# Norms of the first keys from summed squares, and a new order of the start, in a delta-rule attention with two MoE layers

**Trace summary.** How to read it: one execution, slowest core, us unless ns; L and a number is a source line. 1 busy time by engine, 2 the same in 40 slices (tenths; PEclk the granted TensorE clock), 3 DMA queues, 4 the chain that set the end, 5 groups by cost and what they waited for, 6 DMA issues and landing times.

```text
span 798.6 us, 28740 instructions
## 1 busy us (share of the span) xinstructions
PE 764.0 (96%) x12073; PEld 697.9 (87%) x12073; DVE 565.0 (71%) x1503; ACT 358.6 (45%) x1024; POOL 121.6 (15%) x287
## 2 busy tenths in 40 slices
PE   5968999999999999999999999999999999999996
PEld 3546888999899999899999999999999989999996
DVE  7989888868588786787877788644424467777772
ACT  3723533525335253454434435353443555556551
POOL 1000000001010010101001010010102125545563
PEclk9988999999999999999999999999999999999998
DMA  8772121222211223113130211311005336767711
GB/s 283 223 252 69 29 75 49 76 82 68 78 47 61 75 69 101 42 51 93 56 108 23 68 49 43 94 36 55 23 23 198 115 125 198 218 224 237 222 30 32
DMA packets 48094, 79.82 MB, mean 100 GB/s; under 512 B 5788, under 2 KB 35666, under 8 KB 47968
## 3 DMA queue, kind: packets, MB, share of 16 engines
q1 hardware_dynamic: 44544, 73.07, 28.2%
q0 software_dynamic: 3424, 4.93, 2.2%
HBM read 66.55 MB, written 12.80 MB: 99 GB/s over the span
## 4 chain that ended last, share of the span: by engine, by line
issue 72%; DMA 13%; POOL 9%; PE 3%; POOLq 1%; SPq 1%; ACT 0%
DMA id_table<-token,slot 6%; DMA out<-kv_t,ids_all 5%; POOL idle L707 3%; PE psum L1024 2%; POOL kq_t L762 2%; POOL id_table L752 2%; POOL out L788 1%; POOL kq_t L814 1%; DMA id_table<-x_sb 1%; DMA early_x<-moe_w_out 1%; DMA early_x<-moe_w_in 1%; SPq L571 1%; PE psum L1025 1%; POOLq L784 0%; DMA kd<-kq 0%
## 5 line engine op out<-in xcount | busy, mean ns | idle before, releaser
L1051 PE MATMUL psum<-xt_hi,w_hi 128*128 128x256 f32 (+1 forms) x768 | 223.1, 291 | 4.2 <-DVE h_lo L1608 1.9
L1052 PE MATMUL psum<-xt_lo,w_hi 128*128 128x256 f32 (+1 forms) x768 | 215.4, 280 | 0.0
L1053 PE MATMUL psum<-xt_hi,w_lo 128*128 128x256 f32 (+1 forms) x768 | 215.0, 280 | 0.0
L1227 ACT ACTIVATE h_raw<-psum 128x256 f32<-128x256 f32 x192 | 73.7, 384 | 309.8 <-PE psum L1053 308.0
L1478 DVE TENSOR_TENSOR h_lo<-h_raw,h_hi 128x256 fp32r<-128x256 f32 x192 | 81.4, 424 | 147.9 <-ACT h_hi L1228 147.2
L1051 PEld LDWEIGHTS psum<-xt_hi,w_hi 128*128 128x128 f32 x768 | 145.1, 189 | 12.3 <-DVE h_lo L1608 3.8
L1053 PEld LDWEIGHTS psum<-xt_hi,w_lo 128*128 128x128 f32 x768 | 146.0, 190 | 0.0
L1052 PEld LDWEIGHTS psum<-xt_lo,w_hi 128*128 128x128 f32 x768 | 145.3, 189 | 0.0
L1075 PE MATMUL psum<-w_hi,h_hi 128*128 128x394 f32 x384 | 138.2, 360 | 1.1 <-DVE h_lo L1478 1.1
L1077 PE MATMUL psum<-w_hi,h_lo 128*128 128x394 f32 x384 | 131.0, 341 | 0.0
L1076 PE MATMUL psum<-w_lo,h_hi 128*128 128x394 f32 x384 | 131.0, 341 | 0.0
(11 more groups left out here) (188 smaller groups left out, 1080.3 us busy)
## 6 DMA issues: line engine op xcount, KB each, us to landing
kq_t<-kq SPq DMA_DIRECT2D x24, 512.0 KB, 3.3
bp<-moe_w SPq DMA_DIRECT2D x24, 512.0 KB, 4.8
kv_t<-kv SPq DMA_DIRECT2D x24, 384.0 KB, 3.1
bp<-moe_w SPq DMA_DIRECT2D x24, 384.0 KB, 4.9
kd<-kq SPq DMA_DIRECT2D x20, 256.0 KB, 3.4
x_table<-x_sb SPq DMA_DIRECT2D x13, 392.0 KB, 3.1
out<-x_sb SPq DMA_DIRECT2D x12, 384.0 KB, 3.6
dg<-moe_w SPq DMA_DIRECT2D x8, 384.0 KB, 4.1
```

The source lines that it names most:

```text
L1051: m(out, hi, x_hi, start=first, stop=False)
L1052: m(out, hi, x_lo, start=False, stop=False)
L1053: return m(out, lo, x_hi, start=False, stop=last)
L1227: a_.activation(h_raw[i % 2][:, :], up_ps[i % 2][:, 0:G2], ACT.Silu)
```

**Old kernel.**

| | before |
|---|---|
| time, median of 3 runs | 800.71 us (800.24 to 802.08) |
| the profiled execution | 800.43 us, span 798.6 us |
| PE busy | 764.0 us (96%) |
| DVE busy | 565.0 us (71%) |
| ACT busy | 358.6 us (45%) |
| POOL busy | 121.6 us (15%) |

**Task.**

```
k_n = k / (norm(k) + 1e-6)
for t in range(S):
    y[t]  = q[t] @ state
    v_old = state^T k_n[t]
    state = state + beta[t] * outer(k_n[t], v[t] - v_old)
x = silu(x @ w_in) @ w_out          # weights split into high and low fp32r parts in the kernel
x = x + gate * relu(x @ w1[e]) @ w2[e]   # for tokens with x @ w_skip > 0
```

**Patch.** The squares of the raw keys of the first four steps are formed by ScalarE (`key_squares`), summed over the two heads' rows by TensorE with a 128x2 table of zeros and ones, `head_of`, into bank 7, and copied to `nsq` by ScalarE. `squares(0, n)` on VectorE goes. Keys and values of the first two steps are scaled by ScalarE (`first_scales`, one instruction for each head) behind its weight pieces. In `schedule`, `turn(0)` comes behind the norms, `gram(0, 1)` ahead of the weight pieces, `begin(0)` ahead of all weight pieces, and `gram(1, a)` and `mask(1, a)` go into the inversion at steps 10 and 18. `gram(1, 0)` uses banks 6 and 7.

```diff
+        head_of = sb("head_of", [P, 2])
...
-        GRAM_BANK = {(0, 1): 6, (1, 0): 2, (1, 1): 6, (2, 0): 2, (2, 1): 2, (3, 0): 2}
+        GRAM_BANK = {(0, 1): 6, (1, 0): 6, (1, 1): 6, (2, 0): 2, (2, 1): 2, (3, 0): 2}
...
+        ksq = [bp[1][:, 2 * n:2 * n + 2, :].rearrange("p a c -> p (a c)").rearrange("p (h c) -> p h c", h=HP) for n in range(4)]
+        nsq_ps = psum[:, 7, 0:LN]
...
+        FIRST_GRAM_AT = [10, 18]
...
             for n in range(4):
                 s["diag"](0, n)
+                s["key_squares"](n)
             for e in range(2):
                 s["evict"](0, 1, e)
-            for n in range(2):
-                s["squares"](0, n)
-            for n in range(2):
-                s["weights"](n)
-            s["turn"](0)
             for n in range(3):
                 s["norms"](0, n)
-            s["gram"](0, 0)
-            s["mask"](0, 0)
-            for n in range(2, 4):
-                s["weights"](n)
+            s["turn"](0)
             s["spread"](0)
             s["begin"](0)
-            s["scales"](0)
-            s["gram"](0, 1)
-            s["mask"](0, 1)
-            s["scales"](1)
+            for a in range(2):
+                s["gram"](0, a)
+                s["mask"](0, a)
+            for n in range(4):
+                s["weights"](n)
             for k in range(1, Q - 1):
                 s["lanes"](0, k)
                 if k % 2 and 4 + k // 2 < WP:
                     s["weights"](4 + k // 2)
...
-                if k == Q - 5:
-                    for a in range(2):
-                        s["gram"](1, a)
+                if k in FIRST_GRAM_AT:
+                    a = FIRST_GRAM_AT.index(k)
+                    s["gram"](1, a)
+                if k - 1 in FIRST_GRAM_AT:
+                    a = FIRST_GRAM_AT.index(k - 1)
+                    s["mask"](1, a)
             s["turn_back"](0)
+            for t in range(2):
+                s["first_scales"](t)
             for k in range(2):
                 s["rows"](k)
-            for a in range(2):
-                s["mask"](1, a)
...
+            def key_squares(n):            # TensorE
+                if n == 0:
+                    pe.wait_ge(heads_told, 1)
+                    pe.wait_ge(zeros_ready, 1)
+                pe.wait_ge(keys_squared, n + 1)
+                for hp in range(HP):
+                    for q in range(TURN):
+                        x = 2 * (HP * n + hp)
+                        last = m(nsq_ps[Q * q:Q * q + Q, x:x + 2], ksq[n][:, hp, key_block(q ^ hp)], head_of[:, :], start=True, stop=True)
+                if n == 3:
+                    last.then_inc(nsq_done, 1)
...
+                if t == 0 and a == 1:
+                    pe.wait_ge(sq_done, 1)
                 if t == 1:
-                    if a == 0:
-                        pe.wait_ge(w_split, WP)
-                    else:
-                        pe.wait_ge(bp_ready, H)
+                    pe.wait_ge(bp_ready, H + HP * a)
...
+            def key_squares(n):            # ScalarE
+                act.wait_ge(kd_in[n], 16)
+                a_.activation(ksq[n], kd_of(n), ACT.Square).then_inc(keys_squared, 1)
+                if n == 3:
+                    act.wait_ge(nsq_done, 1)
+                    cp(nsq[:, :], nsq_ps).then_inc(sq_done, 1)
+
+            def first_scales(t):
+                act.wait_ge(norm_step, NORM)
+                act.wait_ge(kv_in[t % NB], 16)
+                for a, by in ((0, gamma[0]), (1, norm[0])):
+                    for h in range(H):
+                        x = kv_t[t % NB][:, a, D * h:D * h + D]
+                        last = cp(x, x, scale=by[:, lane(t, h):lane(t, h) + 1])
+                last.then_inc(kv_scaled, 1)
...
+            for a in range(2):
+                for e in range(2):
+                    last = d.memset(head_of[DP * a:DP * a + DP, e:e + 1], float(a == e))
+            last.then_inc(heads_told, 1)
```

More of the change, by code:

```diff
@@ L254, in program @@
         mask_step = sem("mask_step")
+        heads_told, keys_squared, nsq_done = map(sem, ("heads_told", "keys_squared", "nsq_done"))
         zeros_ready = sem("zeros_ready")
@@ L326, in program @@
         SLOTS = 32
+        NORM = 17
         def solved_rows(p, u, hp, b):
@@ L530, in steps @@
             names = [name for name, _ in CHAIN.values()]
-            names += ["mask", "diag", "evict", "squares", "norms", "spread", "begin", "scales", "gram", "turn", "lanes", "turn_back", "weights", "up", "lo", "down",
+            names += ["key_squares", "first_scales", "mask", "diag", "evict", "squares", "norms", "spread", "begin", "scales", "gram", "turn", "lanes", "turn_back", "weights", "up", "lo", "down",
                       "queries", "outputs", "rows", "scores", "first", "split", "x2", "choose", "rank", "place"]
@@ L733, in other_consts @@
                 last.then_inc(tables_ready, 1)
-            def turn(g):
-                if g == 0:
+            def key_squares(n):
+                if n == 0:
                     other_consts()
@@ L777, in first @@
                     gather_rows(ids_in, xg_in, rows_moved)
-            schedule(steps(turn=turn, place=place, first=first))
+            schedule(steps(key_squares=key_squares, place=place, first=first))
             hold(rows_moved, 32)
@@ L1121, in place @@
                     last.then_inc(xgt_ps[b], 1)
-            schedule(steps(first=first, place=place, diag=diag, gram=gram, read=read, solve=solve, carry=carry, update=update, outputs=outputs, weights=weights,
+            schedule(steps(first=first, place=place, diag=diag, key_squares=key_squares, gram=gram, read=read, solve=solve, carry=carry, update=update, outputs=outputs, weights=weights,
                            queries=queries, up=up, down=down, rows=rows, scores=turn_scores, rank=rank_of))
@@ L1264, in split_first @@
                 split(0, 0, x)
-            schedule(steps(begin=begin, solve=solve, keep=keep, weights=weights, up=up, x2=x2, scores=split_scores, split=split_first))
+            schedule(steps(key_squares=key_squares, first_scales=first_scales, begin=begin, solve=solve, keep=keep, weights=weights, up=up, x2=x2, scores=split_scores, split=split_first))
             act.wait_ge(y_ready, 1)
@@ L1343, in squares @@
                     dve.wait_ge(diag_out, diag_count(g, 1))
-                    after(dve, xt_blk_ready, g)
+                    dve.wait_ge(xt_blk_ready, g)
                     d.tensor_tensor(inv[:, :, :], dg[:, :, :], ident_in[:, :].unsqueeze(1).to_broadcast([P, LN, Q]),
@@ L1347, in squares @@
                 else:
-                    dve.wait_ge(sq_done, 2 * g + 1)
+                    dve.wait_ge(sq_done, 2 * g)
                     d.tensor_reduce(nsq[:, :], inv[:, :, :], AX.X, ALU.add).then_inc(sq_done, 1)
-            NORM = 17
             NORM_PART = (0, 5, 12)
@@ L1363, in norms @@
                 if part == 0:
-                    dve.wait_ge(sq_done, 2 * g + 2)
+                    dve.wait_ge(sq_done, 2 * g + 1)
                 if part == 2 and g == 0:
```

**After the run.** Run time went up by 2.0%.

The changed kernel took 817.89 us (median of 6 runs, 814.43 to 819.83), the kernel before 801.39 us beside it (6 runs, 800.24 to 803.58): slower, ratio 1.0198, 95% interval 1.018 to 1.0217, or 16.5 us. The forecast was 810.0 us with a range up to 813.5. The direction was right; the measured time is 7.9 us above the forecast and 4.4 us above the end of its range.

A forecast was written before the change was run, and what follows sets the result against it. The prediction took the start, up to the first attention step, as the bound: late weight pieces on TensorE and VectorE's waits put the first carry near 66.2 us against 56.7, 9.5 us lost, giving 810.0 us, range 805.5 to 813.5.

The forecast's parts named there:

- the 14 weight pieces start late: Start of kernel: ScalarE's copy of low to inv precedes all weight pieces; TensorE gets its first near 21.4 us, not 11.65.
- plus about 0.5 us for the new squares on ScalarE and TensorE: Before the copy to inv: new squares add about 0.5 us to its start, forecast near 19.3 us.
- the forecast's 4.0 us of saving: Ahead of the copy to inv: 2.4 us of squares gone, 1.6 us of masks moved behind it.
- Keep their length within 1.5 us: TensorE from first weight piece: 35.3 us of work keeps its length within 1.5 us; last diagonal product ends near 55.2 us.
- the first stop at the masks of the second step: VectorE's masks wait for key products queued between weight pieces: about 13 us, near 30 to 43 us.
- the forecast's 66.2: First carry starts near 66.2 us against 56.7, some 2 us after the inverse near 64.3: 9.5 us lost.
- Behind it nothing has slack: After the first carry: TensorE is over 95% busy, so the 9.5 us lost there stay lost.
- The rival: If weight pieces do not hold VectorE up, its chain shortens 5.1 us, 3.2 reaching first carry: 797.5 us; chance faster 0.07.

**Why the prediction was right in direction and wrong in size.**

The forecast added up three things. The first weight piece reaches TensorE at 21.4 us instead of 11.65, because the copy to `inv` now stands ahead of it; the block of work that follows on TensorE keeps its 35.3 us; and VectorE, which waits for products queued between the pieces, comes to the first carry (the first products that take a solved block on to the next one) 9.5 us late.

Main cause, foreseen: the 14 weight pieces start late. The change puts ScalarE's copy of `low` to `inv` ahead of all of them, and TensorE, which is nearly full with these pieces (34.1 us busy in the 36.0 us from the first of them, 34.0 in 35.3 before), ends 17 us later (last diagonal product at 63.8 us, 46.9 before). With the new order alone, all else as before, the kernel took 811.48 us beside 801.64, ratio 1.0127 (1.0083 to 1.0171); with the pieces put back at their old places in the full change it took 808.46 us instead of 817.89. So 9 to 10 of the 16.5 us are this.

The step that failed was the term "plus about 0.5 us for the new squares on ScalarE and TensorE". No working stands behind it and no run shows it; it is small even by the sums' own work: each batch of 32 takes 0.60 us on TensorE, and there are four. Above all it took TensorE's instructions to be there when its operands are. In the trace TensorE stands 2.46 and 5.19 us in the middle of the diagonal products with "issue" as the reason (it waits for nothing that the profile shows), where the kernel before has 1.20 us: 6.45 us more. The eviction came at 17.38 us, where 10.45 us before and the 0.5 make 10.95, and the copy to `inv` came at 25.76 us instead of 19.3; from the eviction to the copy the forecast's 4.0 us of saving were there. Of the 6.45 us, 5.19 are the second wait, which every profile with the sums has and the kernel before has not; the rest is a longer first wait, which ranged from 0.99 to 3.83 us over the profiles whatever the kernel.

The forecast booked the new norms as a gain of 1.9 us (2.4 less 0.5). With the norms alone moved, the kernel took 805.97 us beside 801.21, 4.8 us more; with them alone put back in the full change, 814.27 us, 3.6 less. Holding back the loads of weights, keys and values until the sums were done cut the second wait from 5.19 to 1.62 us and the time to 813.23 us; in the changed kernel the DMA engines were 95% busy or more from 10 to 16 us, and the packet of the instruction queue behind which TensorE went on started only at 14.71 us (see the last section). Of those 4.7 us of time, some 2.65 were gained by the first weight piece, the others behind it.

The second step that failed is the length of TensorE's block. "Keep their length within 1.5 us" was right, 36.0 us against 35.3, but the forecast ended the block at 55.2 us by taking the 1.5 us off without a reason, and 21.4 and 35.3 make 56.7. The measured end, 63.8 us, is 8.6 us later: 6.4 from the late start, 1.5 that did not come off, and 0.7 by which the block grew. One thing in it was not counted: the ninth piece's load came late, and ScalarE waited 2.75 us for it (1.49 in the kernel before), TensorE 1.69 us behind it (0.45 before).

The same slip is in the first stop at the masks of the second step, forecast "near 30 to 43 us". It ran from 36.25 to 52.35 us, 6.3 us later at its start and 9.4 at its end. The 43 us leave TensorE about 21 us for its first nine pieces; they took 23.7 us, and in the kernel before 24.6 us, with 1.2 us of key products between them. So the stop was 3 us too short by the rows of the kernel before, and the late load of the ninth piece is no more than a part of that. The first carry came at 75.08 us, 8.9 us behind the forecast's 66.2: 6.4 from the late start and most of the rest from this.

That this stop is a symptom was tested: with the key products and masks back at their old place the kernel took 814.31 us, and VectorE waited 16.07 us at the next thing that needs TensorE. The early products cost something of their own all the same, 804.36 us beside 801.64 with them alone (ratio 1.0039, 1.0013 to 1.0064).

The scalings gave nothing. Alone on ScalarE they took 2 us off VectorE and gave 800.63 us, ratio 0.9988 (0.9964 to 1.0012), no measurable difference: VectorE waited longer for the last diagonal product, 3.06 us instead of 1.56.

The four parts measured alone (new order, new norms, early key products, scalings) add up to +1.27, +0.71, +0.39 and -0.12%, 2.25% in all, beside 1.98% (1.80 to 2.17) for the whole change; since each has an interval of some 0.2 to 0.4% to either side, they account for it.

"Behind it nothing has slack" held: 18.4 us were lost at the first carry of the profiled execution and 19.6 at its end. That execution is the longest of the six; the medians differ by 16.5 us.

The rival, that VectorE's shorter chain brings the time to 797.5 us, had as its condition that the pieces do not hold VectorE up. They did: VectorE was already waiting 1.56 us for TensorE in the kernel before, and with the scalings gone it only waited longer. (Its 5.1 us are also more than the named pieces of work add up to, two of 1.22 us and four of 0.55, 4.6 in all.) Acting on the wait itself did gain: the kernel before with its last three of four diagonal products moved forward between the weight pieces, which removes the wait, took 798.78 us beside 801.43, ratio 0.9968 (0.9951 to 0.9986). That is support and no proof, since its first carry came only 0.5 us earlier and the rest of the 2.65 us is not explained.

**What to carry to other kernels.**

Before work is taken off an engine, look whether that engine waits for another one further on; if it does, the place to act is the other engine's queue. Here 2 us less work on VectorE gave nothing, and moving three products forward in TensorE's order gave 2.65 us. In a static order, what is put ahead of the first item of a full engine's work can delay all of it: here the new order alone made the first weight piece 13.4 us later (25.08 us, 11.65 before) and the time 9.8 us longer. A long wait shows where an engine meets the late work, not what made it late. And many tiny instructions may cost more than their busy time: the 128 sums, about 2.4 us on TensorE as four batches of 0.60 us, came with a second wait of 5.19 us in the changed kernel, 1.62 us with the loads held back, and the new norms alone made the time 4.8 us longer.

**What the runs showed of the hardware.**

As the author reads these traces, TensorE waits for its own instructions at the two places where "issue" stands as the reason. In the kernel before, in the changed one and with the sums behind the diagonal products, the first wait stood behind 222 or 223 matmuls, and in the latter two a second behind 350: 127 or 128 matmuls with their weight loads later, whatever these were. The second one took 4.09 to 5.19 us in the five profiles with the DMA engines 95% busy or more from 10 to 14 us, and 1.62 us in the one with them 3 to 4% busy; the first ranged from 0.99 to 3.83 us over the profiles.

The records of the DMA queues in the same traces show what each wait ends behind. Each page lists a queue of instruction packets, here of the kernel before and of the changed one:

```profile
q8 instruction: 96, 1.57, 0.9%
q8 instruction: 97, 1.59, 0.8%
```

The kernel before has 12,073 matmuls and as many weight loads with its 96 packets of q8, the changed one 12,201 of each with 97; of the other runs, those with 12,073 matmuls have 96 packets and those with 12,201 have 97. In the changed kernel a packet of q8 starts at 7.62 us and takes 0.96 us, to 8.58 (in the DMA view of 7.62 to 7.63 us it stands alone, at 600.6% of 16 engines' 0.01 us), and TensorE goes on at 10.05 us; the next one starts at 14.71 and takes 0.99, to 15.70 (617.5% in the view of 14.71 to 14.72), and TensorE goes on at 17.07. That is 1.4 to 1.5 us from the end of the packet to the next matmul. With the loads held back the second packet starts at 10.43 and takes 0.96, to 11.39 us (599.4% in the view of 10.43 to 10.44), and TensorE goes on at 12.76, again 1.4 us later. What was longer with the full DMA engines is the time until the packet starts: 4.7 us from the matmul behind the first wait to the start of the second packet in the changed kernel, 1.1 us (9.30 to 10.43) with the loads held back. That such a packet holds TensorE's next instructions is the author's reading of the queue's kind and of these times; no view shows a packet's contents.

The kernel before shows the first wait only. Its second packet of q8 starts at 13.74 us and takes 1.03, to 14.77, and TensorE comes to its 351st matmul, among the weight pieces, only around 27 us, some 12 us after the packet has landed.
